# Down projections of ten first-block units in quarter blocks, with seven products in place of eight

### What does this kernel compute?

```python
def _moe_ref(x, w_a, w_b, w_out):
    a = x @ w_a
    b = x @ w_b
    return (a * b @ w_out).astype(np.float32)

def _moe2_ref(x, w_gate, w1, w2):
    logits = x @ w_gate
    ...
    for e in range(E):
        h = np.maximum(x @ w1[e], 0.0)
        ye = h @ w2[e]
        out += P[:, e:e + 1] * ye
    return out.astype(np.float32)

def reference(**kwargs):
    ...
    attn_out = _attn_ref(**attn_kwargs)
    B, H, S, D = attn_out.shape
    x = np.ascontiguousarray(attn_out.transpose(0, 2, 1, 3)).reshape(B * S, H * D)
    x = _moe_ref(x=x, **moe_kwargs)
    return _moe2_ref(x=x, **moe2_kwargs)
```

### Which lines change?

For units 6 to 15 of the first block (all of the second pair and four of the third) the down projection runs as seven quarter-block products of six matmuls instead of eight groups of six. Its hidden operands are seven blocks O0 to O6: three are gated blocks themselves, four are sums of gated blocks, formed on VectorE (gated_sum). ScalarE writes the high part of each of the seven and GpSimd the low part; before, ScalarE wrote four high parts and VectorE four low parts. VectorE makes twelve additions to Y per unit instead of eight, and ScalarE copies two half banks per unit. The weights' block sums for w_out are formed once per slice by GpSimd in units 6 to 11, kept in memory, and fetched in blocks per unit. Bringing the gate logits' matmuls to the end of a unit, and the waits' counts, follow from it.

The core of the diff:

```diff
+    O_FIRST, O_END = V1, M1 - 2
+    O_UNITS = O_END - O_FIRST
...
+        def seven(w):
+            return O_FIRST <= w < O_END
...
+        def out_at(k, pos):
+            return (tmp[:, 0], tmp[:, 1], tmp[:, 0], T2_o[:, :], tmp[:, 3], tmp[:, 2], tmp[:, 3])[pos]
...
+        def out_slots(v):
+            if v - 1 in BUILDS_END:
+                return ((), (1,), (2,), (3,), (4,), (5,), (6,))
+            return ((), (1, 2), (3,), (4,), (5,), (6,), ())
+
+        BUILDS_END = [V1 - 1, 2 * V1 - 1]
+
+        def out_turns(w):
+            if w - 1 in BUILDS_END:
+                return (0, 4), (0, 5), (1, 1), (1, 3), (1, 4), (1, 5), (1, 6)
+            return (0, 1), (0, 4), (0, 5), (1, 1), (1, 3), (1, 4), (1, 5)
+
...
+            def gated_lo(k, pos):
+                pool.wait_ge(o_hi, NP * k + O_HI.index(pos) + 1)
+                nc.gpsimd.tensor_tensor(O[pos][:, 1], out_at(k, pos), O[pos][:, 0].bitcast(F32),
+                                        ALU.subtract).then_inc(o_lo, 1)
...
+            def out_product(v, q):
+                k = v - O_FIRST
+                h, _, pair = DOWN[q]
+                pe.wait_ge(s_wo[q], 16 * (k + 1))
+                pe.wait_ge(o_lo, NP * k + O_LO.index(h) + 1)
+                for half in range(2):
+
+                    if q == 0 and k == 0:
+                        pe.wait_ge(y_acc, NG * V1)
+                    elif q == 0:
+                        pe.wait_ge(o_acc, 12 * (k - 1) + 7 + half)
+                    if q == 0 and half == 1 and v + 1 in BUILDS:
+                        pe.wait_ge(f_g, 4 * v + 4)
+                    if q == 0 and half == 1 and tile_of_logits(v) is not None:
+                        pe.wait_ge(g_lgT, tile_of_logits(v) + 1)
+                    if q == 1:
+                        pe.wait_ge(o_ba, 2 * k + half + 1)
+                    if q in (2, 4, 5, 6):
+                        pe.wait_ge(o_acc, 12 * k + {2: 1, 4: 3, 5: 5, 6: 9}[q] + half)
+                    for n, (a, b) in enumerate(PARTS):
+                        last = nc.tensor.matmul(b_half[pair][half][:, :],
+                                                wo_place(q)[:, a, half * P:(half + 1) * P], O[h][:, b, :],
+                                                start=(q in (0, 5) and n == 0), stop=(n == 2), skip_group_check=True)
+                    last.then_inc(o_half, 1)
...
-                    up(c, 0, n)
-                    up(c, 1, n)
-                    down(w - 1, 4 * s)
-                    up(c, 2, n)
-                    up(c, 3, n)
-                    down(w - 1, 4 * s + 1)
-                    up(c, 4, n)
-                    down(w - 1, 4 * s + 2)
-                    up(c, 5, n)
-                    down(w - 1, 4 * s + 3)
-                    up(c, 6, n)
-
-                    if w > V1 and w % V1 == 1 and s == 0:
-                        gates_up(2 * (w // V1) - 2)
-                    if w > V1 and w % V1 == 1 and s == 1:
-                        gates_fold(2 * (w // V1) - 2)
-                        gates_up(2 * (w // V1) - 1)
-                    if w > V1 and w % V1 == 2 and s == 0:
-                        gates_fold(2 * (w // V1) - 1)
+                    for pos in range(NP):
+                        up(c, pos, n)
+                        if s == 0 and pos == 0 and tile_of_logits(w - 1) is not None:
+                            gates_fold(tile_of_logits(w - 1))
+                        if not seven(w - 1) and pos in (1, 3, 4, 5):
+                            down(w - 1, 4 * s + (1, 3, 4, 5).index(pos))
+                        if seven(w - 1) and (s, pos) in out_turns(w):
+                            out_product(w - 1, out_turns(w).index((s, pos)))
...
+            def gated_hi(k, pos):
+                v = O_FIRST + k
+                if pos in (0, 1, 4):
+                    act.wait_ge(f_g, 4 * v + {0: 1, 1: 2, 4: 4}[pos])
+                else:
+                    act.wait_ge(o_sum, 4 * k + {2: 1, 3: 2, 5: 3, 6: 4}[pos])
+                if k == 0:
+                    act.wait_ge(p_down, NG * (V1 if pos in (1, 5, 6) else V1 - 1))
+                else:
+                    act.wait_ge(o_half, 2 * NP * (k - 1) + 2 * q_of_hidden(pos) + 2)
+                nc.scalar.activation(O[pos][:, 0], out_at(k, pos), ACT.Copy).then_inc(o_hi, 1)
+
...
+            def out_halves(k):
+                for half in range(2):
+                    act.wait_ge(o_half, 2 * NP * k + half + 1)
+                    if k > 0:
+                        act.wait_ge(o_acc, 12 * (k - 1) + 11 + half)
+                    nc.scalar.activation(b_half[0][half][:, :], b_half[1][half][:, :], ACT.Copy).then_inc(o_ba, 1)
...
+            def add_out(w, q, halves=(0, 1)):
+                k = w - O_FIRST
+                p, i = unit_of(w)
+                dh, l = added(q)
+                at = p * PT_N + l * TB
+                for half in halves:
+                    y = Y[:, 2 * dh + half, at:at + TB]
+                    ps = b_half[DOWN[q][2]][half][:, :]
+                    dve.wait_ge(o_half, 2 * NP * k + 2 * q + half + 1)
+                    if i == 0 and q == 1 and half == 0:
+
+                        dve.wait_ge(x_lo, len(X_POOL) * (BUILDS.index(w) + 1))
+                        dve.wait_ge(x_lo2, len(X_DVE) * (BUILDS.index(w) + 1))
+                    if i == 0 and q < 5:
+                        nc.vector.tensor_copy(y, ps).then_inc(o_acc, 1)
+                    else:
+                        nc.vector.tensor_tensor(y, y, ps, ALU.add).then_inc(o_acc, 1)
+
+
+            def gated_sum(k, n):
+                v = O_FIRST + k
+                if n == 0:
+                    dve.wait_ge(f_g, 4 * v + 3)
+                    dve.wait_ge(o_lo, NP * k + 1)
+                    nc.vector.tensor_tensor(tmp[:, 0], tmp[:, 2], tmp[:, 0], ALU.subtract).then_inc(o_sum, 1)
+                if n == 1:
+                    dve.wait_ge(o_sum, 4 * k + 1)
+                    if k > 0:
+                        dve.wait_ge(o_lo, NP * (k - 1) + O_LO.index(3) + 1)
+                    else:
+                        dve.wait_ge(p_down, NG * V1)
+                        dve.wait_ge(s_w2s[1], 16 * (V1 // 2))
+                    nc.vector.tensor_tensor(T2_o[:, :], tmp[:, 1], tmp[:, 0], ALU.subtract).then_inc(o_sum, 1)
+                if n == 2:
+                    nc.vector.tensor_tensor(tmp[:, 2], tmp[:, 1], tmp[:, 2], ALU.subtract).then_inc(o_sum, 1)
+                if n == 3:
+                    dve.wait_ge(o_sum, 4 * k + 2)
+                    dve.wait_ge(f_g, 4 * v + 4)
+                    dve.wait_ge(o_lo, NP * k + O_LO.index(4) + 1)
+                    nc.vector.tensor_tensor(tmp[:, 3], tmp[:, 3], T2_o[:, :], ALU.subtract).then_inc(o_sum, 1)
+
+            def earlier(v, slot):
+                if seven(v - 1):
+                    for q in out_slots(v)[slot]:
+                        add_out(v - 1, q)
+                else:
+                    for g in ((0, 1), (2, 3), (4,), (5,), (), (6,), (7,))[slot]:
+                        accumulate(v - 1, g)
+
+            def low(v, n, f, l):
+                if not seven(v):
+                    g_lo(v, n, f, l)

             for v in range(M1):
                 p, i = unit_of(v)
                 n, of = first_use(v + 1), (p + 1) % PAIRS
                 a, b = 2 * v, 2 * v + 1
-                accumulate(v - 1, 0)
-                accumulate(v - 1, 1)
-                if v > 0:
-                    dve.wait_ge(f_lo, 4 * v - 2)
+                earlier(v, 0)
+                if seven(v - 1):
+                    gated_sum(v - 1 - O_FIRST, 3)
+                tmp_free(dve, v, 1)
                 sum_22(a, tmp[:, 1], tmp[:, 5])
-                accumulate(v - 1, 2)
-                accumulate(v - 1, 3)
-                if v > 0:
-                    dve.wait_ge(f_lo, 4 * v)
+                earlier(v, 1)
+                tmp_free(dve, v, 3)
                 sum_21(a, tmp[:, 3], tmp[:, 4])
-                if v > V1 and v % V1 == 1:
-                    copy_logits(2 * (v // V1) - 2)
-                accumulate(v - 1, 4)
+                earlier(v, 2)
                 if n is not None:
                     operand_sum(n, of, 1)
                 dve.wait_ge(f_a, 2 * v + 1)
@@ -1810,27 +2182,47 @@
                 times(v, 0, bank[BANK_A][:, :])
                 if n is not None:
                     operand_sum(n, of, 3)
-                accumulate(v - 1, 5)
-                g_lo(v, 0, 0, 0)
+                earlier(v, 3)
+                low(v, 0, 0, 0)
+                if seven(v - 1):
+                    add_out(v - 1, out_slots(v)[4][0], (0,))
                 sum_22(b, tmp[:, 5], tmp[:, 5])
+                if seven(v - 1):
+                    add_out(v - 1, out_slots(v)[4][0], (1,))
                 dve.wait_ge(c_22, b + 1)
                 times(v, 1, tmp[:, 5])
-                accumulate(v - 1, 6)
+                if not seven(v - 1):
+                    earlier(v, 5)
                 dve.wait_ge(f_a, 2 * v + 2)
```

(194 more changed lines are left out.)

157 lines of the change are left out of this document (128 added, 29 removed).

### What did one profiled run look like?

One profiled execution on the slowest core, in us unless ns is written; L12 is line 12 of the kernel. 1 busy time (PEld: TensorE's weight loads), 2 busy tenths in 40 slices (PEclk: granted clock), 3 DMA queues, 4 the chain that ended last, 5 costly groups with the idle time before them and its releaser, 6 DMA issues.

```text
span 2539.0 us, 33706 instructions
## 1 busy us (share of the span) xinstructions
PE 2515.9 (99%) x12502; PEld 2067.1 (81%) x12502; DVE 1513.6 (60%) x2224; ACT 951.8 (37%) x1574; POOL 1600.3 (63%) x1320
## 2 busy tenths in 40 slices
PE   8999999999999999999999999999999999999999
PEld 6788888888788888888888888888887888888887
DVE  8544544545675555555566566566566566666666
ACT  5534322323444333344333333333333333333333
POOL 4665100201877777777767777767778776776776
PEclk9999999999999999999999999999999999999999
DMA  9755433333566666666665554554554565455553
GB/s 352 263 223 223 175 149 149 149 150 122 218 230 250 249 252 249 242 236 236 247 246 216 203 211 183 218 205 183 205 209 182 197 249 192 183 223 191 192 223 128
DMA packets 122154, 533.53 MB, mean 210 GB/s; under 512 B 9928, under 2 KB 49032, under 8 KB 102792
## 3 DMA queue, kind: packets, MB, share of 16 engines
q1 hardware_dynamic: 121432, 529.49, 55.5%
q10 hardware_dynamic: 560, 1.89, 0.2%
HBM read 370.82 MB, written 160.53 MB: 209 GB/s over the span
## 4 chain that ended last, share of the span: by engine, by line
PE 93%; POOL 2%; DVE 2%; issue 1%; ACT 1%; DMA 1%; SPq 0%; ACTq 0%; DVEq 0%; POOLq 0%
PE banks L927 47%; PE banks L1026 23%; PE banks L1004 20%; PE banks L893 1%; PE banks L871 1%; DMA W<-w_kept 1%; POOL X L699 1%; PE banks L883 1%; PE banks L903 1%; POOL H L830 0%; ACT X L1208 0%; DVE Y L1672 0%; DVE tmp L1595 0%; PE banks L1047 0%; POOL W L662 0%
## 5 line engine op out<-in xcount | busy, mean ns | idle before, releaser
L927 PE MATMUL banks<-X,W 128*128 128x512 f32 x5550 | 1396.0, 390 | 7.0 <-POOL X L699 2.4
L927 PEld LDWEIGHTS banks<-X,W 128*128 128x128 f32 x5550 | 1039.0, 188 | 232.9 <-issue 8.1
L830 POOL TENSOR_TENSOR H<-tmp,H 128x512 fp32r<-128x512 f32 x448 | 578.7, 1305 | 307.1 <-ACT H L1421 307.0
L1026 PE MATMUL banks<-H,W2n 128*128 128x512 f32 x2688 | 681.9, 389 | 2.4 <-POOL H L830 2.2
L1672 DVE TENSOR_TENSOR Y<-Y,banks 128x512 f32<-128x512 f32 x752 | 497.0, 684 | 292.1 <-PE banks L1026 292.0
L1026 PEld LDWEIGHTS banks<-H,W2n 128*128 128x128 f32 x2688 | 504.3, 188 | 108.7 <-POOL H L830 3.5
L1421 ACT ACTIVATE H<-tmp 128x512 fp32r<-128x512 f32 x448 | 275.8, 629 | 466.3 <-DVE tmp L1702 242.2
L1004 PE MATMUL banks<-W,hid 128*128 128x512 f32 x1536 | 385.1, 389 | 1.1 <-POOL W L671 1.1
L1004 PEld LDWEIGHTS banks<-W,hid 128*128 128x128 f32 x1536 | 288.2, 188 | 61.5 <-POOL W L671 1.6
L699 POOL TENSOR_TENSOR X<-Y,X 128x1024 fp32r<-128x1024 f32 x30 | 77.8, 2598 | 370.7 <-ACT X L1208 370.6
L1649 DVE SCALAR_TENSOR_TENSOR Y<-banks,gate,Y 128x512 f32<-128x512 f32 x224 | 167.2, 747 | 167.5 <-PE banks L1004 166.5
(11 more groups left out here) (117 smaller groups left out, 1916.2 us busy)
## 6 DMA issues: line engine op xcount, KB each, us to landing
W<-w_kept SPq DMA_DIRECT2D x88, 1792.0 KB, 11.1
W2n<-w2n_kept SPq DMA_DIRECT2D x64, 1536.0 KB, 8.5
w_kept<-W SPq DMA_DIRECT2D x44, 1792.0 KB, 8.0
raw<-in_moe_w_dram SPq DMA_DIRECT2D x64, 512.0 KB, 4.3
w2n_kept<-W SPq DMA_DIRECT2D x32, 1024.0 KB, 8.0
w2n_kept<-tmp SPq DMA_DIRECT2D x64, 512.0 KB, 8.1
W2n<-w2n_kept SPq DMA_DIRECT2D x64, 256.0 KB, 3.5
KQ<-in_kq_dram SPq DMA_DIRECT2D x47, 312.0 KB, 5.5
```

Of the source, the lines that this page charges most:

```text
L830: nc.gpsimd.tensor_tensor(H[:, pos, 1], hidden_at(k, pos), H[:, pos, 0].bitcast(F32), ALU.subtract).then_inc(h_lo, 1)
L927: last = nc.tensor.matmul(into[:, :], W1[:, c % 2, ws, w_slot, kc, :], X[:, pos, xs, kc, :], start=(start and kc == 0 and n == 0), stop=(k ...
L1026: last = nc.tensor.matmul(b_half[pair][half][:, :], W2n[k % 2][:, a, blk, half * P:(half + 1) * P], H[:, h, b, :], start=(q in (0, 5) and ...
```

### How long did it take before?

| what | before |
| --- | --- |
| time, median of 3 runs | 2542.05 us (2539.66 to 2543.65) |
| the profiled execution: its own time, its span | 2541.22 us, 2539.0 us |
| PE (TensorE matmul) busy | 2515.9 us, 99% |
| VectorE busy | 1513.6 us, 60% |
| ScalarE busy | 951.8 us, 37% |
| GpSimd (POOL) busy | 1600.3 us, 63% |
| PE's share of the chain that ended last | 93% |
| granted TensorE clock | full in all of 40 slices |

### Faster or slower?

Slower: a run takes 1.3% more time than it did.

| what | before | after |
| --- | --- | --- |
| time, median | 2542.36 us (2539.66 to 2543.65, 4 runs) | 2573.92 us (2571.2 to 2575.53, 4 runs) |
| ratio to before | 1 | 1.0127 (95% interval 1.0115 to 1.0139) |
| span of the profiled execution | 2539.0 us | 2569.3 us |
| mean granted TensorE clock | 1.00 | 0.995 |

The account below looks back on a forecast made before the run. The prediction took TensorE, busy 99% of the span, to bound the kernel: 2542 - 13.6 for the removed matmuls + 20 for added waits at the seams = 2548 us, range 2535 to 2560.

Parts of the forecast that it names:

- The side: Whole kernel: slower by over 0.2% had chance 0.48, within 0.2% 0.30, faster by over 0.2% 0.22.
- The removal: TensorE, ten units: one group of six matmuls fewer per unit, 10 x 1.36 = 13.6 us saved, all on the path.
- The plain seams: Passages between units: TensorE waits for sum_21, 1.3 us plus 0.5 us, so 1.8 us each.
- the queue: VectorE's added sums and additions ahead of sum_21 at a seam: TensorE waits 1.3 us each.
- GpSimd's work beside it: At a seam, GpSimd writes a low part while VectorE works and stretches its operation: 0.5 us added.
- some eight seams: Seams in the changed stretch, all priced alike: 8 x 1.8 = 14.4 us.
- the seam where a new pair begins: Unit 11 to 12, with an operand sum in the same VectorE queue: about 4 us.
- 20 us of extra time: All added waits: 14.4 us at eight seams, about 4 from unit 11 to 12, 1.5 at the stretch's start and end.
- the ends: Start and end of the changed stretch of units: 1.5 us together.

### Why was the prediction wrong?

The prediction gave 2548 us (2535 to 2560) and slower as the likeliest side; the kernel took 2573.9. The side and the kind of cause were right, the size was not.

Some words first. A seam is the passage from one unit to the next on TensorE. A plain seam has nothing else in it; at four seams TensorE also folds the gate logits (eight small matmuls on the copied logits); and at one, from unit 11 to 12, a new pair of token tiles begins, whose operands VectorE, ScalarE and GpSimd build at the same time. The bank of TensorE's second product at a seam comes free with one sum on VectorE, called sum_21.

The main cause of the measured outcome: the change puts three sums of gated blocks into VectorE's queue at the end of each unit, ahead of sum_21 and ahead of the copy of the gate logits. TensorE, 99% busy before, then sat idle for 2 to 3 us at most seams. With these sums moved behind both (and two of ScalarE's high parts behind its seed of the next chain, which goes with it), and nothing removed, the kernel took 2539.6 us instead of 2573.9. So this order held 33 to 34 us, while the change as a whole costs 31.6.

Point by point:

- The removal (ten groups of six matmuls, 13.6 us) was sized rightly. Products still start 1.36 us apart. With only four units changed, away from the passage, the kernel is 6.3 us faster (3.6 to 8.6), where 4 x 1.36 = 5.4 were removed.
- The plain seams were sized nearly rightly: 1.8 us each forecast, 2.04 measured in three of them. The two terms inside were off in opposite ways: the queue was put at 1.3 and GpSimd's work beside it at 0.5. With GpSimd's operation held back until the sums were done, the second sum took 0.69 us instead of 1.66, the seam 1.07, and the kernel 2559.2 us. So the queue was worth 1.07 and the neighbour 0.97. The Trainium skill (GPSIMD Engine Reference, Specifications) states that GpSimd shares its interfaces to SBUF with VectorE and contends with VectorE instructions that have two inputs there; the trace agrees, since the sum with both inputs in SBUF stretched from 0.69 to 1.66 us.
- The step that failed first: "some eight seams" were all priced as plain. In four of them the same diff had put the fold of the gate logits right behind the first product, and the fold waits for a copy two VectorE operations later than the sum that the prediction looked at. They cost 4.6 to 6.3 us each, 20.3 in all, instead of the 7.2 forecast. With the fold three products later and nothing else changed, they cost 0.95 us each and the kernel took 2557.6 us.
- The second: the seam where a new pair begins was given "about 4" us and, with the next plain seam, 5.8. It measured 17.3. The prediction counted one queue and one wait. There were six waits: ScalarE, VectorE and GpSimd each had the short work of the down projection queued behind or ahead of the pair's long operand work, and one wait led to the next. Freeing two of these waits alone gained nothing beyond the noise (2571.7 us), as another took their place; with the other seams mended, three further orders still left 9 to 12 us there.
- The third: the sum had no term for TensorE's clock, so the clock's price was put at nothing. In the changed kernel it fell as low as 0.50 of full (1.2 GHz, with six matmuls lasting 2.76 us instead of 1.52) behind the folds and one long wait of the passage, which cost some 11 us in all, 8 of them at the seams with logits. That this is a price of the idle stretch and not of the work was shown by filling four waits with matmuls whose result is not used: the waits were as long, the clock stayed full behind them, and the kernel took 2564.6 us instead of 2573.9. The Trainium skill (TensorE: Matmul & The Clock Gate, Part 1) states that the clock follows TensorE's recent activity and has these two levels; the trace agrees, with 0.50 behind idle stretches and 1.00 behind the filled ones.

In the sum: 20 us of extra time were forecast and 43.9 measured (6.1 plain seams, 20.3 seams with logits, 17.3 the passage, 0.8 the ends, less 0.6 that the kernel before had too; the clock's 11 us are inside these), against 13.6 removed.

What stays open: whether the passage can be passed without loss at all. Four kernels changed the orders there, and the best still lost 9 us. Seven products on both sides with plain groups around the passage was not tried. It is open too why the clock fell behind some waits and not behind others as long.

### What carries over to other kernels?

When the bottleneck engine is 99% busy, the average load of the others says little: walk each seam and list what stands in their queues ahead of the one operation that the bottleneck needs next, and do this anew for every kind of seam that the change makes (with logits, at a new pair, first, last). Put new work behind such an operation if its own consumer is far off. Four waits of 3 us here cost another 1.6 to 3.3 us each through TensorE's clock, so such a wait can be worth removing even when a larger one stays.

### What did the runs show of the hardware?

- VectorE and GpSimd took turns where both worked from and to SBUF. A VectorE operation with both inputs in SBUF that started while a GpSimd operation ran ended 0.55 us after that one: 0.69 us became 1.66 beside one of 1.73, and 2.86 beside the second of two operand operations. The other way round, GpSimd's low part took 1.73 us instead of 1.28 where a gated sum had started 0.11 us before it, and that sum kept its 0.69. VectorE operations that read a bank of PSUM kept 0.67 to 0.69 us beside the same GpSimd work.
- The clock does not follow the length of one gap alone. In the changed kernel a wait of 3.46 us in the passage left it at 1.00, while waits of 2.66 us at the seams with logits were followed by matmuls at half speed; with GpSimd's low part held back, a wait of 3.47 us at the same place of the passage was followed by a clock of 0.61. A wait of 2.04 us at the seam from unit 9 to 10 left it at full in the changed kernel. In the kernel with the fold moved, the same wait at that seam was followed by two products that took 1.7 us longer in all, and the clock was 0.86 over those 12 us.
